# VectorE takes the next tile's maximum ahead of the current mask, and a tile's denominator, reciprocal and normalisation stand one slot later

## What was changed

The order of VectorE's operations within a slot changes, and GpSimd normalises the tile of the slot before. Nothing else is edited.

```diff
     def dve_window(dve, b):
         for s, jobs in slots(b).items():
             sums, others = split_jobs(jobs)
+            if tile_there(b, s + 1):
+                dve_max(dve, b, s + 1)
+            if tile_there(b, s - 1):
+                dve_denominator(dve, b, s - 1)
+            if tile_there(b, s + 1):
+                dve_threshold(dve, b, s + 1)
+            if tile_there(b, s - 1):
+                dve_inverse(dve, b, s - 1)
             if tile_there(b, s):
                 dve_mask(dve, b, s)
-            if tile_there(b, s + 1):
-                dve_max(dve, b, s + 1)
-            if tile_there(b, s):
-                dve_denominator(dve, b, s)
-            if tile_there(b, s + 1):
-                dve_threshold(dve, b, s + 1)
-            if tile_there(b, s):
-                dve_inverse(dve, b, s)
...
-            if tile_there(b, s):
-                pool_norm(pool, b, s)
+            if tile_there(b, s - 1):
+                pool_norm(pool, b, s - 1)
```

## The computation

```python
# q, k, v: (4, 8, 576, 64); tau = 0.02
scores = 1.0 / np.sqrt(64) * np.matmul(q, k.transpose(0, 1, 3, 2))
thresh = np.max(scores, axis=-1, keepdims=True) - tau
scores = np.where(scores >= thresh, scores, -1000000000.0)
scores = scores - np.max(scores, axis=-1, keepdims=True)
attn = np.exp(scores)
attn = attn / (np.sum(attn, axis=-1, keepdims=True) + 1e-09)
x = np.matmul(attn, v)                 # (batch, seq, heads * 64) = (4 * 576, 512)
x = ((x @ w1) * (x @ w2)) @ w3 @ w_out # w1, w2: 512 x 1024; w3: 1024 x 1024; w_out: 1024 x 512
h = x @ w_in                           # 512 x 2048
out = (h * (1.0 / (1.0 + np.exp(-h)))) @ w_out2
```

## Baseline

| what | value |
|---|---|
| median of 3 runs (lowest to highest) | 1141.74 us (1141.66 to 1143.17) |
| span of the profiled execution | 1139.9 us |
| PE busy | 1072.0 us (94%) |
| DVE busy | 584.6 us (51%) |
| ACT busy | 532.7 us (47%) |
| POOL busy | 551.2 us (48%) |
| mask, L838, mean of 160 | 810 ns |
| maximum, L825, mean of 160 | 750 ns |
| normalisation, L963, mean of 160 | 827 ns |

### One profiled run, no edit

The page is one execution under the profiler, slowest core; times in us unless marked ns, Lnnn a source line. Parts: engine busy times, 40 slices in busy tenths (PEclk is TensorE's granted clock), DMA queues, the critical chain, the costliest instruction groups (busy, mean ns, idle before and its releaser), DMA issues.

```text
span 1139.9 us, 23297 instructions
## 1 busy us (share of the span) xinstructions
PE 1072.0 (94%) x7680; PEld 1013.6 (89%) x7680; DVE 584.6 (51%) x1480; ACT 532.7 (47%) x1223; POOL 551.2 (48%) x869
## 2 busy tenths in 40 slices
PE   4888886999999999999999899999999999999998
PEld 3877775999998999999999899989899898998997
DVE  3767777787876868778778541162121121121220
ACT  4665656665656656666566451332142241231320
POOL 4555557665656656666556421382241341332421
PEclk9999998999999999999999999999999999999999
DMA  7312322112121212121211030501001001001000
GB/s 248 83 46 72 84 53 60 34 43 60 38 55 41 54 48 56 38 65 29 64 40 42 22 148 22 194 13 37 10 28 37 9 28 37 9 28 37 0 19 19
DMA packets 84323, 58.41 MB, mean 51 GB/s; under 512 B 63488, under 2 KB 72192, under 8 KB 83712
## 3 DMA queue, kind: packets, MB, share of 16 engines
q1 hardware_dynamic: 84224, 57.17, 18.0%
HBM read 38.27 MB, written 9.44 MB: 42 GB/s over the span
## 4 chain that ended last, share of the span: by engine, by line
PE 52%; POOL 1%; issue 1%; DVE 1%; ACT 1%; DMA 0%; POOLq 0%; SPq 0%
PE sc_ps L593 16%; PE tr_ps L610 9%; PE trem_ps L610 9%; PE acc_ps L532 8%; PE acc_ps L544 4%; PE sc_ps L469 2%; PE acc_ps L517 2%; PE tr_ps L485 1%; PE acc_ps L499 1%; POOL g_lo L1026 0%; DMA wi_raw<-in_moe_w_in_dram 0%; PE trem_ps L487 0%; POOL wo_hi L1024 0%; POOL x_lo L996 0%; DVE pt_lo L859 0%
## 5 line engine op out<-in xcount | busy, mean ns | idle before, releaser
L1026 POOL TENSOR_TENSOR g_lo<-gate,g_hi 128x256 fp32r<-128x256 f32 x144 | 108.0, 752 | 244.7 <-ACT g_hi L798 244.6
L963 POOL TENSOR_SCALAR prob<-prob,row_inv,p_add 128x576 f32<-128x576 f32 (+1 forms) x160 | 132.4, 827 | 155.9 <-DVE row_inv L853 155.2
L789 ACT ACTIVATE sig<-sc_ps 128x256 f32<-128x256 f32 x144 | 55.3, 384 | 256.7 <-PE sc_ps L593 256.7
L532 PE MATMUL acc_ps<-x_hi,w_hi 128*128 128x288 f32 x512 | 156.4, 305 | 7.4 <-POOL x_lo L996 4.4
L593 PE MATMUL sc_ps<-u_hi,wi_hi 128*128 128x256 f32 x576 | 162.0, 281 | 1.3 <-DVE gate L934 1.3
L593 PE MATMUL sc_ps<-u_lo,wi_hi 128*128 128x256 f32 x576 | 161.6, 281 | 0.0
L593 PE MATMUL sc_ps<-u_hi,wi_lo 128*128 128x256 f32 x576 | 161.3, 280 | 0.0
L532 PE MATMUL acc_ps<-x_hi,w_lo 128*128 128x288 f32 x512 | 150.8, 295 | 0.0
L532 PE MATMUL acc_ps<-x_lo,w_hi 128*128 128x288 f32 x512 | 150.8, 294 | 0.0
L838 DVE SCALAR_TENSOR_TENSOR prob<-sc_ps,thr_bias,prob 128x576 f32<-128x576 f32 (+1 forms) x160 | 129.5, 810 | 22.3 <-ACT prob L637 16.8
L934 DVE TENSOR_TENSOR gate<-sc_ps,sig 128x256 f32<-128x256 f32 x144 | 61.0, 424 | 142.5 <-ACT sig L789 142.4
(11 more groups left out here) (105 smaller groups left out, 2700.7 us busy)
## 6 DMA issues: line engine op xcount, KB each, us to landing
k_st<-k_st SPq DMA_DIRECT2D x64, 144.0 KB, 2.5
u_dram<-u_sb SPq DMA_DIRECT2D x32, 144.0 KB, 1.8
u_raw<-u_dram SPq DMA_DIRECT2D x9, 512.0 KB, 3.9
out_dram<-o_sb SPq DMA_DIRECT2D x18, 256.0 KB, 2.0
qk_nat<-in_q_dram SPq DMA_DIRECT2D x32, 128.0 KB, 2.2
qk_nat<-in_k_dram SPq DMA_DIRECT2D x32, 128.0 KB, 2.4
v_raw<-in_v_dram SPq DMA_DIRECT2D x32, 128.0 KB, 2.2
w_row<-in_moe_w_dram SPq DMA_DIRECT2D x8, 512.0 KB, 3.6
```

The lines of the kernel that those rows point to most:

```text
L532: last = nc.tensor.matmul(acc[:, 0:HALF], w[:, kt, m * P:(m + 1) * P], x[:, kt, cols], start=(kt == 0 and w is hi and x is x_hi), stop=(kt ...
L963: nc.gpsimd.tensor_scalar(p, p, row_inv[0:m, s % 2:s % 2 + 1], p_add[0:m, :], ALU.mult, ALU.add).then_inc(normed, 1)
L1026: nc.gpsimd.tensor_tensor(g_lo[:, m, :], gate[:, m % 2, :], g_hi[:, m, :].bitcast(F32), ALU.subtract).then_inc(g_lo_made, 1)
```

## Forecast, written ahead of the run

The prediction took TensorE to bound windows 1 to 3. To 1142 us it added 14 us for twelve slots without a dense job, 6 us for ordinary slots and zero for window 0, giving 1162 us, range 1144 to 1182.

## Timing with the edit

Change in run time: +4.0%.

The changed kernel took 1188.62 us (median of 4 runs, 1187.34 to 1190.84) where the kernel before took 1142.34 us: 46.3 us more, a ratio of 1.0399 with a 95% interval of 1.0379 to 1.0420. The profiled execution spans 1186.7 us.

What follows compares the result with a forecast made beforehand.

Steps and rivals of the forecast that it cites:

- the two waits it named: TensorE waits for the mask, which frees the next scores' buffer, and for the normalisation, which releases the transposes.
- What bounds the kernel: Windows 1 to 3: TensorE bounds, busy 98.05 us of 100; at best about 8 us could be won.
- The short slots: Twelve slots without a dense job: transposes 1.2 us late, scores about 1.0 us, mostly the same time; about 14 us.
- the term for the ordinary slots: Ordinary slots of some 3.5 us: room left close to zero; 6 us in all where GpSimd's slot is fuller.
- "I count zero" for window 0: Window 0: TensorE already has gaps, the mask no longer waits for the exponential, short slots get longer chains; zero net.
- The strongest way to the other side: Window 0: VectorE runs ahead, giving back some 25 us against 14 lost, about 1131 us; faster by over 0.2%: 0.12.

## Looking back

### Why the prediction missed

The prediction said slower, 1162 us, at most 1182 us; it was slower and took 1188.6 us. The direction and the two waits it named held, and the loss was more than twice what it added up: 46.3 us in place of 20.

In what follows, short slots are the twelve at `t` = 1 that hold no dense job (`t`, 0 to 4, is the number of a slot within its head), and a seam is the place where one window ends and the next begins.

- **What bounds the kernel** held. In windows 1 to 3 TensorE was busy 98 us of 100, so little could be won there (they run from 195 to 651 us, and two per cent of that are 9 us, where the prediction had 8), and every delay of what releases its work was a delay of the end.
- **The main cause.** The change makes both things late that TensorE waits for, and each alone costs about as much as the other. With only the maximum moved ahead of the mask the kernel took 1167.6 us, 25.5 us more than before: the scores that need the mask's buffer wait, since the mask now follows a maximum that waits for the scores just made. With the normalisation alone one slot later and its reciprocal as early as the slot allows, it took 1170.5 us, 27.4 us more: the transposes wait for the normalised tile. In windows 1 to 3 the two traces lose 15.7 and 18.0 us, together 33.7 us, and the change loses 35.4 us there: the two delays add up. The other 11 us belong to window 0, in another way (below). The change also puts the reciprocal behind the maximum; with denominator and reciprocal moved to the front of the slot the changed kernel took 1177.5 us, 11.1 us less.
- **The short slots** held in size. The prediction priced the twelve at 1.2 us each, 14 us; they were 1.4 us longer, 1.9 us at a seam, about 16 us. It had read the gaps well; that a gap of 1.08 us makes the slot 1.4 us longer was missing.
- **The step that failed first** is the term for the ordinary slots: "the room left is close to zero; I estimate 6 us in all where a slot of GpSimd is fuller". The twelve slots at `t` = 0 with one dense job lost 1.0 us each, 12 us, and some 7 us more went at the seams and in smaller pieces. About three quarters of the slots lost nothing, so the room was there; it was used up where GpSimd's queue is full, as the prediction had said, but at twice its price. On GpSimd the normalisation moved behind all that the slot before had left in the queue: with the mask in its old place and the reciprocal ready 1.9 us early, it still began only when the split product of 0.80 us and the q/k split of 0.88 us were done, and TensorE still waited 0.92 us. With the q/k split alone put behind the normalisation, the changed kernel's wait there fell from 1.02 to 0.47 us and its time from 1188.6 to 1182.0 us.
- **The step that failed second** is "I count zero" for window 0. With the change in window 0 alone the kernel took 1153.2 us, 11.0 us more than before. The prediction weighed waits against gaps, and in the sum of the waits it was right: from the first tile to tile 40 TensorE's idle time was 33.1 us before and 33.4 us after the whole change, with less of it behind the split of the transposed tile (15.7 us became 4.8 us) and more behind the mask (3.9 us became 12.5 us) and the remainder (4.7 us became 8.3 us). What it left out is that the same products took longer: TensorE was busy 146.7 us in place of 137.3 us. With them went the granted clock, at 1.2 GHz for 47 us of window 0 in place of 20 us. Twelve of its 40 intervals hold 29 us more at the lower clock, and 9.1 of the 9.7 us that the window lost. Over the eight kernels with a trace the busy time of window 0 rises in step with the time at 1.2 GHz, from 137.3 us with 20 us of it to 147.8 us with 53 us. How much of the loss would be left at full clock no run shows. By the two prices that the traces give, 1.6 us for 8.5 us where TensorE has gaps and 1.2 us for 3.4 us where it has hardly any, the 27 us more make some 5 to 10 us, an estimate.
- **The strongest way to the other side** was that VectorE, no longer standing before the exponential, would run ahead in window 0 and give back 25 us. VectorE's idle time before the mask did fall from 22.3 to 0.7 us, and that before the maximum rose from 20.9 to 57.7 us. It waited elsewhere, and window 0 grew from 170.4 to 180.1 us.

### What to carry to other kernels

When an operation is moved one slot later in a software pipeline, take its room from the consumer's side, slot type by slot type: how long before its use the result was ready, and how much later it will be, with the whole queue of the engine that does it and not only the operation that releases it. Where the bounding engine has no idle time, the shortest slots and the slots with the fullest helper engine decide, and the mean slot says little. Where it has idle time, look at its busy time as well as its waits: here the same idle time came with products that took longer, at a lower granted clock. An operation that waits for the newest product of the bounding engine does not belong ahead of one that releases its next work.

### What the runs showed of the hardware

A tiny operation can be held for long. The threshold (L831) writes two elements a row from two inputs in SBUF; in the changed kernel it took 0.22 us at most when it began outside GpSimd's operations, and 0.52 us in the median (up to 1.0 us) in the 103 cases where it began during a GpSimd operation with two inputs. In 90 of them it ended 0.01 to 0.02 us after that operation, as here:

```profile
443.13 0.88 POOL L948 TENSOR_TENSOR qk_nat<-qk_nat 128x320 fp32r<-128x320 f32 x1 [1.69 <-ACT qk_nat L618]
443.21 0.82 DVE L831 SCALAR_TENSOR_TENSOR thr_bias<-tb_mul,row_max,tb_add 128x2 f32<-128x2 f32 x1
```

GpSimd ended at 444.01 and the threshold at 444.03. The denominator and the reciprocal, which read one tensor, kept 0.20 and 0.15 us in the same stretches. In the changed kernel both the reciprocal and the mask stand behind this threshold. The Trainium skill, "SBUF — State Buffer", section "SBUF: two separate sides", states that VectorE and GpSimd share a port pair which one of them holds for a whole instruction, for VectorE among others when it has two inputs in SBUF; the 0.82 us here agrees with that.

The granted clock of TensorE fell to its lower level (1.2 of 2.4 GHz) in more stretches after the change: from 37 us on, where the records of both traces run, for about 51 us, against about 10 us before. Most of it lies in window 0, and 3.4 us behind each seam, where TensorE had just stood waiting (0.72 and 0.90 us at the seam from window 1 to 2).

The price of such a stretch can be read behind the last tile, where the program of all eight kernels is dense work. From the last tile to the second dense block it took 83.6 to 83.7 us in the three traces with no stretch at the lower clock, and 84.9 to 85.4 us in the five with one of 3.4 us: 1.2 to 1.8 us more. The second dense block, at 2.4 GHz, took 405.4 us in all eight.

A mean clock can hide the start of a run: ahead of 36.8 us the record of the kernel before lists nothing, which counts as 1.00, and yet four products of the scores took 1.33 us at 27 us and 0.78 us at 104 us.
